# Attention's block-diagonal products as two 64x64 matmuls instead of one 128x128

**Trace summary.** One profiled execution on the slowest core, in us unless ns is written; L12 is line 12 of the kernel. 1 busy time (PEld: TensorE's weight loads), 2 busy tenths in 40 slices (PEclk: granted clock), 3 DMA queues, 4 the chain that ended last, 5 costly groups with the idle time before them and its releaser, 6 DMA issues.

```text
span 2424.5 us, 34270 instructions
## 1 busy us (share of the span) xinstructions
PE 2351.5 (97%) x12342; PEld 2007.9 (83%) x12342; DVE 775.5 (32%) x1352; ACT 558.6 (23%) x1037; POOL 516.1 (21%) x407
## 2 busy tenths in 40 slices
PE   7999999889999999999999999999999999999996
PEld 5798999867888888888888888888888888788885
DVE  5877776263222222222222222222222222311111
ACT  3443333331121112112112112111111211322211
POOL 3222022221131122113113113012211301522221
PEclk9999999989999999999999999999999999999998
DMA  9555342211011001002002001000100200100000
GB/s 184 83 80 80 57 67 37 76 68 46 6 37 31 9 14 55 9 4 61 9 9 61 9 9 52 13 9 21 49 9 8 59 7 9 52 14 13 13 18 21
DMA packets 235503, 88.64 MB, mean 37 GB/s; under 512 B 180144, under 2 KB 228272, under 8 KB 235440
## 3 DMA queue, kind: packets, MB, share of 16 engines
q1 hardware_dynamic: 235440, 87.79, 16.6%
HBM read 76.66 MB, written 11.11 MB: 36 GB/s over the span
## 4 chain that ended last, share of the span: by engine, by line
PE 76%; DVE 1%; issue 1%; POOL 0%; DMA 0%; ACT 0%; DVEq 0%; ACTq 0%; POOLq 0%
PE mbank L1088 32%; PE mbank L1102 32%; PE mbank L1259 8%; PE mbank L1274 4%; DVE sums L1026 0%; DVE x_lo L1221 0%; DMA stage<-v3o 0%; POOL early L946 0%; DVE early L1010 0%; DVE h_lo L1001 0%; DVE x_hi L1224 0%; ACT h_hi L975 0%; ACT x_lo L1184 0%; DVE stage L1237 0%; DVEq L725 0%
## 5 line engine op out<-in xcount | busy, mean ns | idle before, releaser
L1001 DVE SCALAR_TENSOR_TENSOR h_lo<-mbank,h_hi 128x512 fp32r<-128x512 f32 x384 | 265.5, 692 | 963.5 <-ACT h_hi L975 963.4
L975 ACT ACTIVATE h_hi<-mbank 128x512 fp32r<-128x512 f32 x384 | 229.5, 598 | 1265.5 <-PE mbank L1088 1265.5
L1088 PE MATMUL mbank<-x_hi,w_hi 128*128 x1152 | 450.7, 391 | 12.1 <-DVE h_lo L1001 10.6
L1088 PE MATMUL mbank<-x_hi,w_lo 128*128 x1152 | 450.3, 391 | 0.0
L1088 PE MATMUL mbank<-x_lo,w_hi 128*128 x1152 | 450.2, 391 | 0.0
L1102 PE MATMUL mbank<-h_hi,w_hi 128*128 128x512 f32 x1152 | 448.6, 389 | 0.0
L1102 PE MATMUL mbank<-h_hi,w_lo 128*128 128x512 f32 x1152 | 448.4, 389 | 0.0
L1102 PE MATMUL mbank<-h_lo,w_hi 128*128 128x512 f32 x1152 | 448.3, 389 | 0.0
L946 POOL TENSOR_TENSOR early<-early 128x512 f32 (+1 forms) x144 | 182.5, 1296 | 1119.7 <-DVE early L1010 1093.7
L1088 PEld LDWEIGHTS mbank<-x_hi,w_hi 128*128 128x128 f32 x1152 | 217.3, 189 | 58.7 <-issue 13.4
L1088 PEld LDWEIGHTS mbank<-x_hi,w_lo 128*128 128x128 f32 x1152 | 217.5, 189 | 45.3
(11 more groups left out here) (158 smaller groups left out, 2291.0 us busy)
## 6 DMA issues: line engine op xcount, KB each, us to landing
stage<-in_moe_w_dram SPq DMA_DIRECT2D x128, 192.0 KB, 2.6
early<-p_rows SPq DMA_DIRECT2D x48, 256.0 KB, 3.3
k_pad<-in_k_dram SPq DMA_DIRECT2D x12, 384.0 KB, 6.5
k_raw<-in_k_dram SPq DMA_DIRECT2D x24, 192.0 KB, 5.0
q_pad<-in_q_dram SPq DMA_DIRECT2D x12, 384.0 KB, 6.8
v_raw<-in_v_dram SPq DMA_DIRECT2D x24, 192.0 KB, 4.3
x_rows<-y SPq DMA_DIRECT2D x96, 48.0 KB, 2.0
early<-x_rows SPq DMA_DIRECT2D x6, 768.0 KB, 5.7
```

What stands on the lines that cost most here:

```text
L975: act.activation(h_hi[:, f % RING], banks[f % 2][:], ACT.Relu).then_inc(high_h, 1)
L1001: dve.scalar_tensor_tensor(h_lo[:, f % RING], banks[f % 2][:], 0.0, h_hi[:, f % RING].bitcast(F32), ALU.max, ALU.subtract).then_inc(low_h, 1)
L1088: mm = pe.matmul(banks[f % 2][:], w[:, f, rows], x[:, k, tile], start=first, stop=(k == K - 1 and x is xl))
```

**Old kernel.**

- time, median of 3 runs (lowest to highest): 2431.74 us (2425.94 to 2433.03)
- span of the profiled execution: 2424.5 us
- TensorE matmul busy: 2351.5 us (97%), 12342 instructions
- TensorE weight load busy: 2007.9 us (83%)
- VectorE / ScalarE / GpSimd busy: 775.5 / 558.6 / 516.1 us (32% / 23% / 21%)
- HBM traffic over the span: 36 GB/s

**Reference program.**

```python
# q, k, v: (4, 8, 768, 48); beta: (4, 8, 768)
k_n = k / (np.linalg.norm(k, axis=-1, keepdims=True) + 1e-06)
state = np.zeros((B, H, D, D), dtype=np.float32)
for t in range(S):
    kt, vt, bt = (k_n[:, :, t], v[:, :, t], beta[:, :, t, None])
    y[:, :, t] = np.einsum('bhd,bhde->bhe', q[:, :, t], state)
    v_old = np.einsum('bhde,bhd->bhe', state, kt)
    state = state + bt[:, :, :, None] * np.einsum('bhd,bhe->bhde', kt, vt - v_old)
# then: out = sum over 8 experts of P[:, e] * (relu(x @ w1[e]) @ w2[e]), P normalised in 8 rounds
# then: ((x @ v1) * (x @ v2)) @ v3 @ v_out
```

**Patch.** Each block-diagonal product becomes two matmuls, one per head: 64 partitions of weights and data in, 64 partitions of the bank out, the same columns streamed by each. The copies of `gram` and `gates` from their banks take the two diagonal blocks (64 partitions x 256 elements each) in place of one 128x512 copy. The hardware loop over groups, which ran two groups in a turn, is written out. The transposes stay whole.

```diff
--- before.py
+++ after.py
@@ -23,6 +23,7 @@
 QP = PAIRS // QUADS
 BLK = 32
 NBLK = 128 // BLK
+HEADS = (slice(0, HALF), slice(HALF, 2 * HALF))
 
 SUBTRACT0 = (4, 5, 6, 7)
 UPDATE0 = (14, 15, 16, 17)
@@ -170,13 +171,10 @@
 
             return BODY * g + (2 if isinstance(g, int) and g == GROUPS - 1 else 3) * (TURN + WIDE)
 
-        def loop(eng, body):
-
-            with eng.Fori(0, GROUPS // 2 - 1) as g2:
-                for s in range(2):
-                    body(2 * g2 + s, g2, s, True, True)
-            body(GROUPS - 2, GROUPS // 2 - 1, 0, True, False)
-            body(GROUPS - 1, GROUPS // 2 - 1, 1, False, False)
+        def loop(body):
+
+            for g in range(GROUPS):
+                body(g, g // 2, g % 2, g < GROUPS - 1, g < GROUPS - 2)
 
         @block.sync
         def _(sp):
@@ -263,7 +261,7 @@
                 store_v3o(i - 2)
             sp.wait_ge(made, at_q(0) + TURN)
             load_pad(q_tokens, 1, q_pad, qp_loaded)
-            loop(sp, body)
+            loop(body)
             for b in range(QUADS):
                 sp.wait_ge(y_stored[b], 32 * GROUPS * GROUP + 1)
             sp.wait_ge(w_loaded, 16 * (K + 1))
@@ -321,14 +319,16 @@
             for par in range(2):
                 pool.memset(k_diag[par], 0.0).then_inc(diag_zero, 1)
             values(0, 0)
-            loop(pool, body)
+            loop(body)
 
         @block.scalar
         def _(act):
             def copy_wide(at, n, dst, p):
 
                 act.wait_ge(made, at + n + 1)
-                act.copy(dst[:, p:p + 4].rearrange("q p t -> q (p t)"), prep_bank[n % 4][:]).then_inc(copied, 1)
+                bank = prep_bank[n % 4][:, 0:4 * HALF].rearrange("q (p t) -> q p t", p=4)
+                for head in HEADS:
+                    act.copy(dst[head, p:p + 4, head], bank[head]).then_inc(copied if head.start else first_rows, 1)
 
             def copy_turned(at, n, dst):
 
@@ -417,7 +417,7 @@
                 act.wait_ge(v3o_stored[s], 16 * FC // 2)
             act.wait_ge(turned_zero, 2)
             keys(1, 1)
-            loop(act, body)
+            loop(body)
 
         @block.vector
         def _(dve):
@@ -550,7 +550,7 @@
 
             invert(0, between0)
             give_blocks(0)
-            loop(dve, body)
+            loop(body)
 
         @block.tensor
         def _(pe):
@@ -572,7 +572,10 @@
 
                 out = bank(at, TURN + j)
                 for i in range(4):
-                    mm = pe.matmul(out[:, i * 128:(i + 1) * 128], k_turned[par][:, 4 * j + i], rhs[:, 4 * j + i], start=True, stop=True)
+                    slot = 4 * j + i
+                    for head in HEADS:
+                        mm = pe.matmul(out[head, i * HALF:(i + 1) * HALF], k_turned[par][head, slot, head], rhs[head, slot, head],
+                                       start=True, stop=True)
                 mm.then_inc(made, 1)
 
             def keys(g, par):
@@ -602,8 +605,10 @@
                             pe.wait_ge(copied, at_t(g) + j + 1)
                         for i in range(16):
                             p, wide = 16 * j + i, min(3, 16 - i)
-                            mm = pe.matmul(out[0:FIRSTS, i * BLK:(i + wide) * BLK], gram[par][:, p, 0:FIRSTS], rhs[:, p:p + wide].rearrange("q p t -> q (p t)"),
-                                           start=True, stop=True)
+                            for head in HEADS:
+                                first = slice(head.start, head.start + BLK)
+                                mm = pe.matmul(out[first, i * BLK:(i + wide) * BLK], gram[par][head, p, first],
+                                               rhs[head, p:p + wide].rearrange("q p t -> q (p t)"), start=True, stop=True)
                         mm.then_inc(made, 1)
 
             def body(g, gh, par, nxt, nxt2):
@@ -616,9 +621,11 @@
 
                         for j in range(QP):
                             for i, (lhs, rhs) in enumerate(terms):
-                                mm = pe.matmul(banks[b][0:rows, j * D:(j + 2) * D], lhs[:, c * PAIRS + b * QP + j, 0:rows],
-                                               rhs[:, b, j:j + 2].rearrange("q p d -> q (p d)"),
-                                               start=(i == 0), stop=(i == len(terms) - 1))
+                                for head in HEADS:
+                                    cols = slice(head.start, min(head.stop, rows))
+                                    mm = pe.matmul(banks[b][cols, j * D:(j + 2) * D], lhs[head, c * PAIRS + b * QP + j, cols],
+                                                   rhs[head, b, j:j + 2].rearrange("q p d -> q (p d)"),
+                                                   start=(i == 0), stop=(i == len(terms) - 1))
                         return mm
 
                     for b in range(QUADS):
@@ -679,7 +686,7 @@
             pe.wait_ge(v3o_ready, FC)
             queries(0, 0)
             keys(1, 1)
-            loop(pe, body)
+            loop(body)
 
 
 def experts(nc, x_rows, w_gate, w1, w2, v1, v2, out, p_rows, v3o, early):
```

**Effect.** The edit saved 0.91% of the run time.

The changed kernel takes 2409.1 us (median of 3 runs, 2405.13 to 2409.81) against 2431.74 us: a ratio of 0.9909, with a 95% interval of 0.9882 to 0.9935. It is faster by about 22.6 us.

What follows compares the result with a forecast made beforehand. TensorE was taken to set attention's pace, busy 59.98 of 62 us. Of at most 84 us of TensorE time saved, 40 us (some 8 a group, five groups) would arrive before VectorE binds: 2,393 us, range 2,370 to 2,440.

Steps and rivals of the forecast that it cites:

- the 40 us that were forecast: Whole kernel: some 8 us a group gained over five groups before VectorE's chain and fixed order bind, 40 us.
- The heads overlap: Split products on TensorE: a pair's two heads mostly run at once, about 90 ns in place of 118 in chunk products.
- The rival forecast of 2,640 us: TensorE: heads take turns, about 3,450 instructions become two of some 85 ns, 170 for about 110; slower given 0.24.
- The load set the pace: Wide matmuls on TensorE: weight load, not the stream, sets their time, 118 ns at 128 columns; streaming needs some 85.
- TensorE's total: Chunk products save 54 us of TensorE time, key and query products 30; 84 us in all, as an upper bound.
- ScalarE's two half copies instead of one cost a little and stay hidden: Bank copies on ScalarE: two half copies replace one, at a small hidden cost; no size given.
- That wait goes first: VectorE's inverting chain: its wait for the copies of the keys' products, four times 8.4 us, is the first to go.
- VectorE's chain and fixed order bind: Attention groups: VectorE, busy 48.69 of 62 us, limits the gain to some 8 us a group.
- Unrolling: Loop over groups: writing it out brings next to nothing.

**Why the prediction was right, and where its size was wrong.**

The kernel got faster by 22.6 us (2431.74 to 2409.1 us), because the two heads of a pair run in the array at the same time: in compose, TensorE's part of the inversion, an instruction takes 44 ns with the heads issued alternately, and 85 with one head after the other. It did not get the 40 us that were forecast, mainly because the copies that came with the key and query products made ScalarE the bound of that phase: emptying a bank (one buffer of matmul output) in two instructions took it 0.78 us, and 0.50 in one, and with one the kernel took 2385.91 us. The measured time lies in the forecast range of 2,370 to 2,440 us, but that range also held the time of before, so it says little for the sum; the mechanism was right in TensorE, and wrong in where the gain arrives.

**The heads overlap: right.** The prediction held that everything hangs on whether the two heads of a pair run at once, that they mostly do, and that a pair would cost about 90 ns in place of 118. A 64x64 matmul instruction measured 45 ns, so 90 ns a pair. With the same matmuls ordered head after head, those of compose (32 instructions of one head in a row) cost 85 ns each, 9.57 us in place of 5.13 for one half of that phase, and the kernel took 2516.67 us, of which some 18 us are a group at a low clock. (The rival forecast of 2,640 us took 170 ns a pair for every product; with 8 instructions of one head in a row the overlap mostly survived, at 56 ns.) The Trainium skill says in "TensorE: Matmul & The Clock Gate", Part 3 on packing small matmuls, that matmuls at different tile positions of the array run concurrently; this trace agrees, at 45 against 85 ns.

**The load set the pace: consistent, not shown.** The prediction took the width of the weights to set the time of a whole fp32 matmul (118, 104 and 93 ns at 128, 112 and 96 columns). The changed kernel's matmuls cost 45 ns at 64 and 44 at 32 columns of weights (17.4/384 and 14.9/336), so the width no longer matters much. No run changed the width alone.

**TensorE's total: within its bound, but 30 us of it were worth little.** 84 us of its time were given as an upper bound, 54 for the chunk products and 30 for the key and query products; its busy time fell by 64.4 us. The key and query products did give 30.7 us of busy time (98.6 to 67.9). Of this hardly anything reached the kernel: with their copies whole it took 2385.91 us, and with these products not split at all 2392.13, a difference within the intervals (0.9796 to 0.9851, and 0.9825 to 0.9882).

**"ScalarE's two half copies instead of one cost a little and stay hidden": wrong, and the main cause of the shortfall.** Before, ScalarE paused for TensorE in the phase of queries and keys, 20.3 us a group. After, TensorE makes a bank of products in 0.68 us, ScalarE needs 0.78 us to copy it in two parts, and ScalarE works without a pause for 22.2 us. With all products split, but the two heads' blocks put where one instruction can copy the bank whole (0.50 us), the phase took ScalarE 17.6 to 18.4 us, and the kernel took 2385.91 us, some 23 us less than the change. With the key and query products and their copies put back as they were it took 2392.13 us: this part of the change, as made, costs time. The Trainium skill says in "TensorEngine Tiling (Array Packing)", PSUM Bottleneck, that tiling speeds up TensorE but not the emptying of PSUM (the matmul's output buffers), and that the copy may become the limit after a fourfold speedup; the trace agrees in kind, with the 22.2 us without a pause, and here TensorE's products had become only 98.6/67.9 = 1.45 times faster.

**"That wait goes first": wrong.** VectorE's wait for the copies of the keys' products was to be where the gain arrives. It grew from 8.4 to 10.5 us a group; the last copy now ends 2.0 us behind the end of the last product (303.37 and 301.35), and before the change 0.6 us (237.10 and 236.48). With whole copies it fell to 6.3 to 6.7 us, and with VectorE's share of the chunk work put earlier in its chain to 5.2.

**VectorE's chain and fixed order bind: right, and earlier than thought.** The prediction had 8 us a group before this bound. One group, by what TensorE starts (compose, then the write, the first products that take VectorE's `delta`, then the next group's queries; us, from its timeline; all but the second and the last row at a clock of 1.00, and the last is the shortest of four groups, which took 60.4 to 65.5):

| kernel | compose to first write | first write to queries | queries to next compose | group |
|---|---|---|---|---|
| before | 16.3 | 31.4 | 20.3 | 67.9 |
| after (clock 0.95) | 17.6 | 27.2 | 20.8 | 65.6 |
| after, wait filled with matmuls | 17.6 | 26.2 | 20.7 | 64.5 |
| key and query products and copies as before | 16.2 | 26.2 | 20.3 | 62.7 |
| products split, copies whole (clock 0.97) | 16.2 | 27.3 | 17.0 | 60.4 |

The first column is set by VectorE, which needs some 15 us from the keys' last copy to its first subtraction (169.29 to 184.28 us before, 237.88 to 252.80 after), whatever TensorE does; there TensorE now waits 4.7 us. The second column is what the change gains in the loop, 4 to 5 us. The third is ScalarE's and gains nothing until its copies are whole, 17.0 to 18.4 us then. In the last group, where VectorE inverts nothing and ScalarE copies no keys or queries, the same work from the first compose to the last update fell by 7.9 us (434.71 to 480.70, and 420.85 to 458.93). The prediction had put 8 us on each of five groups, by way of VectorE's wait; that path was wrong, so the agreement of the sizes is chance. With VectorE's share of the chunk work put four steps earlier in its chain the kernel took 2396.02 us.

**The clock: not in the prediction.** From the first compose to the last the granted clock was 0.99 before and 0.96 after. With 80 more matmul instructions a group issued before the wait for VectorE it was 0.99 again, a group took 64.5 us in place of 65.6 to 66.7, and the kernel 2398.93 us (ratio 0.9869, 0.9853 to 0.9886, just touching the change's 0.9882 to 0.9935). So a part of the gain, 5.9 us in that stretch, went into matmuls at the lower level of the clock (1.2 in place of 2.4 GHz): behind the 4.7 us in which TensorE stood still the write phase took 4.41 us, and 3.40 with the wait filled. It is the smaller part: the kernel with whole copies was the fastest of all at a clock of 0.95 in that stretch.

**Unrolling: right.** The loop written out alone measured a ratio of 0.9992 (0.9983 to 1.0002). It does remove one stop of TensorE of 3.3 us, and whether that counts in the changed kernel is not separated.

No run had whole copies, VectorE's earlier places and the filled wait together, so what they give together is open.

**What to carry to other kernels.**

When matmuls get shorter, count again what empties their banks: here two copies of half a bank cost 0.78 us and one whole copy with unused blocks in it 0.50, and that alone was worth about as much as the change (23 and 22.6 us). Pack block-diagonal pairs into the array by issuing the parts alternately, not part after part. And take the gain of a faster engine from the phase in which nothing else binds (the last group: 7.9 us), then ask in every other phase who ends its wait.

**What the runs showed of the hardware.**

Two fp32 matmuls on opposite corners of the array, writing the same PSUM bank on different partitions, overlapped: for 96 columns 45 ns an instruction with 64x64 weights and 44 with 64x32, against 85 ns with 64x32 in turn. The overlap reaches beyond neighbours in the queue: with 8 instructions of one head in a row each still cost 56 ns. A wait of 4.7 us in a group of 65.6 us came with a mean granted clock of 0.95, and issuing 80 matmul instructions that nobody needs before it made the group shorter, 64.5 us at a clock of 1.00. A low clock did not always come with a wait at the time: with the heads in turn the granted clock stayed at 0.50 from 340 to 360 us while TensorE was busy for all of the 20 us.
